# The sinks' weights in eight copies, and their product with v as one fp32r matmul over high and low parts

**Profile.** The page is one execution under the profiler, slowest core; times in us unless marked ns, Lnnn a source line. Parts: engine busy times, 40 slices in busy tenths (PEclk is TensorE's granted clock), DMA queues, the critical chain, the costliest instruction groups (busy, mean ns, idle before and its releaser), DMA issues. The chain is left out here.

```text
span 580.7 us, 9136 instructions
## 1 busy us (share of the span) xinstructions
PE 548.1 (94%) x3200; PEld 477.9 (82%) x3201; DVE 396.6 (68%) x426; ACT 315.5 (54%) x557; POOL 277.8 (48%) x233
## 2 busy tenths in 40 slices
PE   6999999989679999999678999999999999999997
PEld 6998999879679999999576888888888888888885
DVE  5668786613715445666517988988889888888883
ACT  4778776716004334546217776656655565755653
POOL 7756453000121111101007988976666767667663
PEclk9899999989779999999988999999999999999999
DMA  8945380039727679998240211100100000100002
GB/s 274 323 166 155 120 265 11 2 118 388 290 66 235 221 249 395 396 395 323 80 145 20 72 56 53 55 1 27 65 19 0 1 1 1 72 1 0 1 1 73
DMA packets 41256, 74.60 MB, mean 128 GB/s; under 512 B 15727, under 2 KB 15727, under 8 KB 41216
## 3 DMA queue, kind: packets, MB, share of 16 engines
q1 hardware_dynamic: 38048, 65.11, 31.7%
q10 hardware_dynamic: 1728, 5.24, 2.9%
q0 software_dynamic: 1440, 3.73, 2.0%
HBM read 63.26 MB, written 11.80 MB: 129 GB/s over the span
## 5 line engine op out<-in xcount | busy, mean ns | idle before, releaser
L1441 DVE RECIPROCAL den<-den 128x512 f32<-128x512 f32 x48 | 160.9, 3352 | 35.1 <-POOL den L1247 35.1
L1298 PE MATMUL moe_h_ps<-x_hi,work 128*128 128x512 f32 x384 | 97.1, 395 | 3.9 <-DVE g L1446 2.7
L1247 POOL TENSOR_TENSOR den<-den,side 128x512 f32<-128x512 f32 x48 | 62.2, 1296 | 79.1 <-ACT den L1371 79.1
L1298 PEld LDWEIGHTS moe_h_ps<-x_hi,work 128*128 128x128 f32 x384 | 72.7, 190 | 20.8 <-DVE g L1446 3.2
L912 PEld LDWEIGHTS h_ps<-x_tok,w_sb 128*128 128x128 f32 x576 | 67.0, 195 | 2.3 <-issue 1.7
L912 PE MATMUL h_ps<-x_tok,w_sb 128*128 128x128 f32 x576 | 67.3, 279 | 1.4 <-ACT x_tok L939 1.4
L1365 ACT ACTIVATE square<-moe_h_ps 128x512 f32<-128x512 f32 x48 | 28.6, 595 | 65.1 <-PE moe_h_ps L1298 65.1
L1240 POOL TENSOR_TENSOR g_lo<-g,g_hi 128x512 fp32r<-128x512 f32 x48 | 62.1, 1294 | 3.3 <-ACT g_hi L1393 3.3
L1249 POOL TENSOR_TENSOR g<-g,square 128x512 f32<-128x512 f32 x48 | 62.0, 1291 | 2.6 <-ACT g L1376 2.6
L1317 PE MATMUL o_ps<-w_out_hi,g_hi 128*128 128x512 f32 x144 | 57.6, 400 | 0.4 <-ACT g_hi L1393 0.4
L1318 PE MATMUL o_ps<-w_out_lo,g_hi 128*128 128x512 f32 x144 | 57.0, 396 | 0.0
(11 more groups left out here) (176 smaller groups left out, 1052.3 us busy)
## 6 DMA issues: line engine op xcount, KB each, us to landing
w_raw<-in_w SPq DMA_DIRECT2D x32, 512.0 KB, 7.6
w_sb<-in_w SPq DMA_DIRECT2D x8, 2048.0 KB, 11.4
k_raw<-in_k SPq DMA_DIRECT2D x12, 512.0 KB, 3.5
q_raw<-in_q SPq DMA_DIRECT2D x12, 512.0 KB, 4.2
x_tok<-in_w_in ACTq DMA_DIRECT2D x8, 512.0 KB, 6.8
v_sb<-in_v SPq DMA_DIRECT2D x4, 768.0 KB, 6.4
rows_dram<-x_tok SPq DMA_DIRECT2D x2, 1536.0 KB, 6.5
mixed_dram<-x_tok SPq DMA_DIRECT2D x2, 1536.0 KB, 10.6
```

What stands on the lines that cost most here:

```text
L1247: pool.tensor_tensor(den[d][:], den[d][:], side[c % 2][:], ALU.add).then_inc(den_ready, 1)
L1298: mm = pe.matmul(h_ps[bank % HB][:], w[:, k, f], x[:, k, :], start=n == 0 and k == 0, stop=n == len(parts) - 1 and k == z.KD - 1)
L1441: nc.vector.reciprocal(den[d][:], den[d][:]).then_inc(inv_ready, 1)
```

**Timings so far.**

| | before |
|---|---|
| median of 3 runs | 583.53 us |
| the profiled execution's own time | 582.55 us |
| its span in the trace | 580.7 us |
| TensorE matmul busy in the span | 548.1 us (94%) |
| VectorE / ScalarE / GpSimd busy | 396.6 / 315.5 / 277.8 us |
| TensorE matmuls of `v_sink` (L314) | 32 instructions (16 fp32 matmuls), 11.3 us busy |
| attention's share of the span | about the first 120 us |

**Task.**

```python
# B, H, S, D = 2, 8, 768, 64; n_sink = 4; window = 128
scores = scale * np.matmul(q, k.transpose(0, 1, 3, 2))
is_sink = pos[None, :] < int(n_sink)
in_window = (rel >= 0) & (rel < int(window))     # rel = query position - key position
scores = np.where(is_sink | in_window, scores, -1000000000.0)
a = np.exp(scores - np.max(scores, axis=-1, keepdims=True))
a = a / (np.sum(a, axis=-1, keepdims=True) + 1e-09)
x = np.matmul(a, v)
# then: a layer of experts chosen by argmax (1536 rows, 8 experts),
# and a layer with a rational activation between two matrices
```

**Patch.** The 16 weights of the sinks are packed eight times side by side (128 columns) and transposed to 128 partitions. ScalarE copies the transposed tile out as fp32r, which is its high part; in the lower 64 partitions VectorE then subtracts that from PSUM, which leaves the low part. v_sink has 128 rows as well, four blocks of 32: GpSimd makes its high part once a group and puts the low part in two quarters. One fp32r matmul over 128 rows adds all four products of high and low parts. The column of ones comes from a VectorE reduction of the identity at the start.

```diff
-        v_sink = [sb(f"v_sink{g}", [G * n_sink, G, VW]) for g in range(2)]
+        v_first_raw = [sb(f"v_first_raw{g}", [P, G, VW]) for g in range(2)]
+        v_sink = [sb(f"v_sink{g}", [P, G, VW], F32R) for g in range(2)]
-        sink_probs = [sb(f"sink_probs{i}", [P, G * n_sink]) for i in range(2)]
+        sink_probs = [sb(f"sink_probs{i}", [P, P]) for i in range(2)]
-        sink_probsT = [sb(f"sink_probsT{i}", [G * n_sink, P]) for i in range(2)]
+        sink_probsT = [sb(f"sink_probsT{i}", [P, P], F32R) for i in range(2)]
...
                 sp.dma_start(v_sb[g][:, :, :, 0:z.DH], v[b, g]).then_inc(v_loaded[g], 16)
-                sp.dma_start(v_sink[g][:, :, 0:z.DH], v_first[b, g]).then_inc(v_loaded[g], 16)
+                if n >= 2:
+                    sp.wait_ge(v_sink_ready, 2 * (n - 1))
+                sp.dma_start(v_first_raw[g][:, :, 0:z.DH], v_first[b, g]).then_inc(v_loaded[g], 16)
...
+            def split_v_sink(n):                      # GpSimd, once a group
+                b, g = n // 2, n % 2
+                pool.wait_ge(v_loaded[g], 32 * (b + 1))
+                if n < 2:
+                    pool.wait_ge(sink_ones, g + 1)
+                else:
+                    pool.wait_ge(summed, (n - 1) * z.QT)
+                pool.wait_ge(q_low_ready, (n + 1) * THIRDS)
+                pool.tensor_scalar(v_sink[g][:], v_first_raw[g][:], 1.0, None, ALU.mult).then_inc(v_sink_high, 1)
+                pool.wait_ge(v_sink_high, n + 1)
+                for half, low in enumerate((slice(P // 4, P // 2), slice(3 * P // 4, P))):
+                    pool.wait_ge(v_sink_ready, 2 * n + half)
+                    pool.tensor_tensor(v_sink[g][low], v_first_raw[g][low], v_sink[g][low].bitcast(F32), ALU.subtract).then_inc(v_sink_ready, 1)
...
                     if sink_step(j) > 0:
-                        pe.wait_ge(sink_evac, sink_step(j))
+                        pe.wait_ge(sink_low_ready, sink_step(j))
                     pe.transpose(sink_probsT_ps, sink_probs[j % 2][:], keep.ident[:])
...
                 if i >= 2:
-                    pe.wait_ge(sink_evac, sink_step(j) + 1)
+                    if i == 2:
+                        pe.wait_ge(v_sink_ready, 2 * (n + 1))
+                    pe.wait_ge(sink_low_ready, sink_step(j) + 1)
                     pe.matmul(sums_ps, sink_probsT[j % 2][:], v_sink[g][:], start=True, stop=False, skip_group_check=True)
...
-                    act.activation(sink_probs[j % 2][:].rearrange("p (h n) -> p h n", h=G), probs[j % 2][:, :, 2 * P:W], ACT.Copy).then_inc(sinks_packed, 1)
+                    act.activation(sink_probs[j % 2][:].rearrange("p (w h n) -> p w h n", w=COPIES, h=G),
+                                   probs[j % 2][:, :, 2 * P:W].unsqueeze(1).to_broadcast([P, COPIES, G, n_sink]), ACT.Copy).then_inc(sinks_packed, 1)
...
+            def sink_low(j):                          # VectorE, 16 times
+                low = slice(P // 2, P)
+                dve.wait_ge(sink_evac, sink_step(j) + 1)
+                nc.vector.tensor_tensor(sink_probsT[j % 2][low], sink_probsT_ps[low], sink_probsT[j % 2][low].bitcast(F32),
+                                        ALU.subtract).then_inc(sink_low_ready, 1)
...
                 if j < STEPS and place(j)[1] >= 2:
                     place_sinks(j)
+                if 0 <= j - LAG_T < STEPS and place(j - LAG_T)[1] >= 2:
+                    sink_low(j - LAG_T)
                 if 0 <= j - 1 - LAG_O < STEPS:
                     normalise(j - 1 - LAG_O)
```

More of the change, by code:

```diff
@@ L8 @@
 AX_X = mybir.AxisListType.X
+AX_XY = mybir.AxisListType.XY
 F32 = mybir.dt.float32
@@ L61, in attention @@
     W = 2 * P + n_sink
-    assert n_sink * G <= P and 1 <= window <= P and n_sink >= 1 and z.QT == 2 * THIRDS
+    COPIES = P // (G * n_sink)
+    assert 2 * n_sink * G == P // 4 and 1 <= window <= P and n_sink >= 1 and z.QT == 2 * THIRDS
     with ExitStack() as ctx:
@@ L94, in attention @@
         sink_scores_ps = out_ps[:, 512 - sink_cols:].rearrange("p (h w n) -> p h w n", h=G, w=2)
-        sink_probsT_ps = sink_ps[0:G * n_sink, 0:P]
+        sink_probsT_ps = sink_ps[:, 0:P]
         assert sink_cols + G * VW <= 512
@@ L122, in attention @@
         sink_evac = sem("sink_evac")
+        sink_low_ready = sem("sink_low_ready")
+        v_sink_high = sem("v_sink_high")
+        v_sink_ready = sem("v_sink_ready")
         summed = sem("summed")
@@ L164, in _ @@
                     sp.wait_ge(zeroed, 7)
-                    sp.wait_ge(sink_ones, 4)
                 if n >= 2:
@@ L196, in _ @@
             for g in range(2):
-                pool.memset(v_sink[g][:], 0.0).then_inc(zeroed, 1)
+                pool.memset(v_first_raw[g][:, :, z.DH:], 0.0).then_inc(zeroed, 1)
                 pool.memset(v_sb[g][:, :, :, z.DH + 1:], 0.0).then_inc(zeroed, 1)
@@ L203, in _ @@
             pool.memset(mask[:, 1, 0:n_sink], 0.0).then_inc(masks_ready, 1)
[L205 to L214, removed]
             pool.memset(keep.w_route[:], 0.0).then_inc(zeroed, 1)
@@ L233, in _ @@
                 pool.tensor_tensor(q_hi, raw[1][z.DH:, p], q_hi.bitcast(F32), ALU.subtract).then_inc(q_low_ready, 1)
+                if p == THIRDS - 1:
+                    split_v_sink(n)
+                    pool.wait_ge(v_sink_ready, 2 * (n + 1))
         @block.tensor
@@ L405, in _ @@
         def _(dve):
+            dve.wait_ge(ident_ready, 1)
+            for g in range(2):
+                dve.wait_ge(zeroed, 3 * (g + 1))
+                nc.vector.tensor_reduce(v_first_raw[g][:, :, z.DH], keep.ident[:].rearrange("p (w o h n) -> p o h w n", w=4, o=2, h=G)[:, 0],
+                                        AX_XY, ALU.add).then_inc(sink_ones, 1)
             c = third(0)
@@ L1515, in first_rows @@
     def first_rows(a):
-        rows = np.zeros((B, 2, G, n_sink, G, D), a.dtype)
+        rows = np.zeros((B, 2, 4, 128 // 4, G, D), a.dtype)
         for h in range(G):
-            rows[:, :, h, :, h] = a.reshape(B, 2, G, S, D)[:, :, h, :n_sink]
-        return rows.reshape(B, 2, G * n_sink, G, D)
+            rows[:, :, :, h * n_sink:(h + 1) * n_sink, h] = a.reshape(B, 2, 1, G, S, D)[:, :, :, h, :n_sink]
+        return rows.reshape(B, 2, 128, G, D)
     arrays = {
```

**Effect.** The edit cost 5.3% of the run time.

The changed kernel takes 616.12 us (median of five runs, 609.97 to 628.6) where the kernel before takes 583.53 us: a ratio of 1.053 with a 95% interval of 1.0468 to 1.0592. It is 32.6 us slower, with the sign of the forecast and over four times its size. The execution in the trace is the longest of the five (628.6 us, span 626.8), so it shows the loss larger than the median does. This longest run counts as a slow one and the ratio leaves it out; the median of the other four is 614.0 us.

The account below looks back on a forecast made before the run. TensorE was taken to bound attention. Per group, waits of 4 x 0.87 + 2 x 0.5 less savings of 4 x 0.49 gave +2.5 us, ten for four groups, taken as +7.5 on 583.5: 591.0 us, range 585.5 to 597.0.

Parts of the forecast that it names:

- The saving on the sink matmul: TensorE in attention: an fp32r matmul costs 0.15 us where the fp32 one held 0.64, saving 7.8 us over 16 steps.
- The chain in one iteration: ScalarE's copy, VectorE's subtraction (0.28 us), then normalisation: TensorE starts to weigh at 67.40, 0.87 us later; net +0.38.
- What TensorE can do ahead of the wait: Sink scores run ahead of the wait; in two iterations per group without them the wait is about 0.5 us longer.
- the 2.5 foretold: Net loss per group of six attention iterations: 4 x 0.87 + 2 x 0.5 - 4 x 0.49 = +2.5 us.
- The cut from 10 to 7.5 for slack: Four groups' ten us lowered to +7.5: iterations not all tightly packed, pipeline only filling in the first group.
- The way to the other side: VectorE finds ScalarE's copy long done, TensorE queued elsewhere; the wait hides: 577 us. Faster by over 0.2% had 0.13.
- GpSimd's splits and the wider load fall into slack: GpSimd's splitting of v_sink and the wider load in attention were to add no time.

**Why the prediction had the direction right and the size wrong.**

The main cause of the outcome is the subtraction's place in VectorE's queue, ahead of the normalisation that frees the PSUM bank for TensorE, and what TensorE's idling then does to its own clock. With the subtraction moved behind the normalisation and nothing else changed the kernel takes 577.71 us, not 616.12, and beats the 583.5 before. With nothing but VectorE's wait for ScalarE's copy, ahead of the normalisation, put into the kernel before, it takes 622.54.

**The saving on the sink matmul** was put at 0.49 us in each of 16 steps, 7.8 in all. Right: between the start of the sink scores and that of the next matmuls TensorE needs 0.57 us in place of 1.08, that is 0.51. As a time it shows less: the change without its subtraction takes 576.80 us, 6.3 less than before. Part of the rest may be a longer wait of TensorE for the packed sinks (4.9 us in 11 waits with the subtraction moved last, 2.2 in 4 before).

**The chain in one iteration** was right. Foretold were 3.34 us from the first weight load of the transposes to TensorE's restart (64.06 to 67.40), and in the changed kernel it is 3.52 (62.67 to 66.19); the subtraction was put at 0.28 us and takes 0.29. The iteration takes 5.27 us at full clock.

**What TensorE can do ahead of the wait** is the step that failed in the stall. The forecast let the sink scores run first, so that in the iterations that have them only the weighing comes 0.87 us later. But the sink scores share the bank of the sums, and the kernel waits for the normalisation before them: from the transpose of the sinks to the sink matmul it is 3.84 us (43.78 to 47.62) and not 2.36 as before (64.17 to 66.53), which is 1.48 more. In an iteration without sink scores it is 3.31 (38.51 to 41.82) against 1.92 (59.77 to 61.69), 1.39 more, where the forecast had about 1.37. A group is six iterations, one for each tile of queries, and two of each kind in it make the stall 2 x (1.48 - 0.87) = 1.2 us longer than the 2.5 foretold, about 3.7 net. With TensorE kept busy by useless matmuls, so that the clock stays at 1.00 through the body of attention, a group took 29.72 us against 26.1 before, which is 3.6 more. For four groups that is 14.5 us in place of 10. The cut from 10 to 7.5 for slack was wrong as well: in that run each of the first three groups took 29.7 us.

**The clock** was no term of the sum at all, and this is the larger miss. The changed kernel has TensorE busy for 3.7 to 3.9 of 5 us at full clock, then long stretches at 0.50, in which its matmuls take twice as long and it is never idle. Filling the waits gives back 12.7 us in the changed kernel (10.6 if its longest run is left out) and 12.5 in the kernel before with the wait alone (622.54 to 610.02). What is left with filling, 603.44 us, is 20 us more than before, but not all of it is stall: its clock fell to 0.83 in the last steps of attention, with 0.50 from 130 to 136 us. So of the 32.6 us the stall has at most 20, and by the groups about 14.5 as an estimate; the clock has at least the 10.6 to 12.7 that the filling gave back. How the rest divides is open. The stall alone would have given about 583.5 + 14.5 = 598 us, just above the 597.0 at which the range ended; the clock took the time to 616. It also goes with the spread of 19 us between runs of the changed kernel, whose mean granted clock ran from 0.944 (609.97 us) over 0.927 (618.62) to 0.913 (628.6).

**The way to the other side**, that the wait hides and 577 us come out, did not happen as the kernel stands. It is what comes out once the order is mended: 577.71 us, and 576.12 with ScalarE's copy moved forward too.

**"GpSimd's splits and the wider load fall into slack"** held: all of them are in the kernels at 576 to 578 us.

**What to carry to other kernels.**

A short operation put into an engine's queue costs what it waits for, not what it takes: before it goes in, ask what stands behind it in that queue and which engine needs that, and place it behind what others wait for. Where TensorE works without gaps, a new gap of a microsecond in each iteration is to be priced twice, once as idle time and once as the matmuls at half the clock that may follow (here an estimated 14.5 us of stall and at least 10.6 of clock). When several outputs share a PSUM bank and the program waits for its reader before it writes there, a late reader holds up every one of them, so count the wait from the first write into the bank.

**What the hardware showed beyond that.**

A matmul over few rows between matmuls over 128 was dearer than the same over 128. In fp32 the distance from the sink scores to the next matmuls was 1.08 us with 16 rows and 0.89 with 128; in fp32r it was 0.75 with 64 and 0.57 with 128. Filling the sink matmul of the kernel before up to 128 rows, in fp32 and with no other gain in view, made it 3.7 us faster (579.42 against 583.10). In the trace the weight load into or out of the 64-row shape starts only together with its own matmul, while between equal shapes it starts ahead of it. The page "TensorE: Matmul & The Clock Gate" of the Trainium skill says (section "The mechanism") in its list of what overlaps that a weight load overlaps matmuls in flight only when it goes to other rows of the array; a sentence above that list also allows for loads into a background weight buffer. The trace differs from the list: a load for all 128 rows started at 66.25 us, under a matmul over all 128 rows that ran for 0.37 us from 66.17, and 0.13 us ahead of its own matmul. With 64 rows this lead was gone, on the way in and on the way out. Why is not shown.
